# Sink probabilities copied into the zero quarters of the own and left squares, with side tiles of values, in place of sink squares

**Profile.** How to read it: one execution, slowest core, us unless ns; L and a number is a source line. 1 busy time by engine, 2 the same in 40 slices (tenths; PEclk the granted TensorE clock), 3 DMA queues, 4 the chain that set the end, 5 groups by cost and what they waited for, 6 DMA issues and landing times.

```text
span 488.1 us, 8877 instructions
## 1 busy us (share of the span) xinstructions
PE 476.9 (98%) x3310; PEld 424.9 (87%) x3310; DVE 275.4 (56%) x650; ACT 208.5 (43%) x443; POOL 227.8 (47%) x244
## 2 busy tenths in 40 slices
PE   5999999999999999999999999999999999999997
PEld 4777889889888899998888998898898998999895
DVE  6778875886675327653221366556843559443324
ACT  5898876776673431113331343123422224242210
POOL 4554552643262679305886549975313222242200
PEclk9999999999999999999999999999999999999999
DMA  5764323432301333102675224343132111221002
GB/s 184 264 196 152 109 89 119 123 126 83 109 3 50 97 123 110 50 0 60 214 240 172 66 69 126 112 131 105 43 130 85 46 44 43 104 72 64 1 0 86
DMA packets 28364, 48.81 MB, mean 100 GB/s; under 512 B 3104, under 2 KB 9248, under 8 KB 28320
## 3 DMA queue, kind: packets, MB, share of 16 engines
q1 hardware_dynamic: 28176, 48.23, 31.0%
q10 hardware_dynamic: 144, 0.00, 0.0%
HBM read 41.93 MB, written 6.29 MB: 99 GB/s over the span
## 4 chain that ended last, share of the span: by engine, by line
PE 94%; DVE 3%; ACT 1%; issue 1%; DMA 1%; DVEq 0%; ACTq 0%
PE bank L1218 26%; PE bank L1219 25%; PE bank L1220 25%; PE bank L1300 5%; PE bank L1257 4%; PE bank L1233 3%; PE bank L1234 2%; PE bank L1292 1%; PE bank L1273 1%; PE bank L1506 1%; DVE masked L969 1%; DMA par_i<-params 1%; DVE q_st L953 0%; PE bank L1265 0%; DVE q_st L958 0%
## 5 line engine op out<-in xcount | busy, mean ns | idle before, releaser
L647 POOL TENSOR_TENSOR sw_lo<-stage,sw_hi 128x512 fp32r<-128x512 f32 x32 | 44.0, 1398 | 108.4 <-ACT sw_hi L735 108.4
L772 ACT ACTIVATE probs<-masked,small 128x288 f32<-128x288 f32 (+1 forms) x96 | 49.0, 512 | 32.2 <-DVE small L969 30.2
L609 POOL TENSOR_TENSOR k_lo<-k_raw,k_hi 128x512 fp32r<-128x512 f32 x23 | 29.7, 1292 | 60.2 <-ACT k_hi L701 60.2
L1218 PE MATMUL bank<-hch_hi,wc_hi 128*128 128x512 f32 x144 | 56.4, 392 | 0.0
L1219 PE MATMUL bank<-hch_lo,wc_hi 128*128 128x512 f32 x144 | 56.4, 392 | 0.0
L1220 PE MATMUL bank<-hch_hi,wc_lo 128*128 128x512 f32 x144 | 56.0, 389 | 0.0
L969 DVE CUSTOM_DVE_ANT_0 masked<-bank,masks 128x288 f32<-128x288 f32 (+1 forms) x96 | 40.7, 426 | 22.5 <-PE bank L1234 20.0
L1233 PE MATMUL bank<-k_hi,q_st 128*128 128x288 f32 (+1 forms) x96 | 34.7, 363 | 4.3 <-DVE q_st L953 3.6
L1143 DVE TENSOR_TENSOR st<-bank,st 128x512 f32<-128x512 f32 x16 | 11.1, 692 | 49.4 <-PE bank L1220 49.4
L751 ACT ACTIVATE hch_hi<-bank 128x256 fp32r<-128x256 f32 x16 | 6.1, 384 | 64.6 <-PE bank L1220 64.6
L628 POOL TENSOR_TENSOR wc_lo<-stage,wc_hi 128x512 fp32r<-128x512 f32 x24 | 32.2, 1343 | 2.0
(11 more groups left out here) (176 smaller groups left out, 1404.0 us busy)
## 6 DMA issues: line engine op xcount, KB each, us to landing
stage<-w_c SPq DMA_DIRECT2D x36, 256.0 KB, 2.9
stage<-parked SPq DMA_DIRECT2D x32, 256.0 KB, 2.6
k_raw<-kT SPq DMA_DIRECT2D x23, 256.0 KB, 2.8
q_raw<-qT SPq DMA_DIRECT2D x23, 256.0 KB, 3.2
v_sl<-vL SPq DMA_DIRECT2D x12, 264.0 KB, 3.1
parked<-sw_raw SPq DMA_DIRECT2D x6, 512.0 KB, 4.0
outT<-out_sb SPq DMA_DIRECT2D x11, 256.0 KB, 2.2
stage<-w_sp SPq DMA_DIRECT2D x12, 192.0 KB, 2.5
```

The lines of the kernel that those rows point to most:

```text
L609: pool.tensor_tensor(k_lo[:, hs, c0:c0 + P], raw, k_hi[:, hs, c0:c0 + P], ALU.subtract).then_inc(k_ready, 1)
L647: pool.tensor_tensor(lo, staged(n), hi, ALU.subtract).then_inc(w_lo_ready, 1)
L772: act.activation(probs[:, n % N_PROB, 0:w], masked[:, n % N_MASKED, 0:w], ACT.Exp, bias=least[:, n % 8:n % 8 + 1], scale=-1.0).then_inc(ex ...
L1218: pe.matmul(out, a_hi, b_hi, start=first, stop=False, skip_group_check=skip)
```

**Old kernel.**

| | us |
|---|---|
| time, median of 3 runs (lowest to highest) | 489.25 (489.13 to 489.81) |
| the profiled execution's own time | 489.97 |
| its span in the profile | 488.1 |
| TensorE busy (share of the span) | 476.9 (98%) |
| VectorE busy | 275.4 (56%) |
| ScalarE busy | 208.5 (43%) |
| GpSimd busy | 227.8 (47%) |
| share of the engines on the chain that ended last | TensorE 94%, VectorE 3%, ScalarE 1% |

**Reference program.**

```python
def _attn_ref(q, k, v, n_sink, window):
    scores = np.matmul(q, k.transpose(0, 1, 3, 2)) / np.sqrt(D)
    pos = np.arange(S)
    is_sink = pos[None, :] < int(n_sink)
    rel = pos[:, None] - pos[None, :]
    keep = is_sink | ((rel >= 0) & (rel < int(window)))
    scores = np.where(keep, scores, -1000000000.0)
    a = np.exp(scores - np.max(scores, axis=-1, keepdims=True))
    a = a / (np.sum(a, axis=-1, keepdims=True) + 1e-09)
    return np.matmul(a, v)
...
x = _moe_ref(x=x, **moe_kwargs)
return _moe2_ref(x=x, **moe2_kwargs)
```

**Change tried.** The sink squares go, with their gather, turn, eviction, product and block matrix. A query in the first half of a tile has only zeros in the last 64 keys of its own square, and one in the second half only zeros in the first 64 keys of its left square. For tiles with sinks outside the squares, two ScalarE copies for each pair of heads (64 partitions, 2 x 32 columns each) put the 32 sink probabilities over those zeros before the pair is turned. Two side tiles of values hold, for the own square, the first 64 keys' values followed by those of the sinks, and for the left square the sinks' values in place of the first 32 keys; they are loaded for each such tile (8 loads of 128 x 1056 float32), and the value products read them where a copied square half is multiplied.

```diff
     for _m in range(N_PAIR):
         if turn_step(_m) == _step:
             TURNS.append(("pair", _m))
-            if _m % 2 and _m // 4 % NT >= 2:
-                TURNS.append(("sink", _m // 2))
     for _t in range(TILES):
         if x_turn_step(_t) == _step:
             TURNS.append(("x", _t))
 turn_index = {u: n for n, u in enumerate(TURNS)}
 
-SINK_GROUPS = [g for kind, g in TURNS if kind == "sink"]
-sink_n = {g: n for n, g in enumerate(SINK_GROUPS)}
+SIDED = [t for t in range(TILES) if t % NT >= 2]
+sided_n = {t: n for n, t in enumerate(SIDED)}
+placed_n = {m: n for n, m in enumerate(m for m in range(N_PAIR) if m // 4 in sided_n)}
...
-        vs_sl = at("vs_sl", A_VS, [2 * GV])
+        v_side = [at(f"v_side{i}", E_S + 2 * H * DV * i, [2, H * DV]) for i in range(2)]
         masked = at("masked", A_MASKED, [N_MASKED, BAND])
         probs = at("probs", A_PROBS, [N_PROB, BAND])
         p_t = at("p_t", A_PT, [N_PT, 512])
-        p_ts = at("p_ts", A_PTS, [2, P])
-        p_cat = at("p_cat", A_CAT, [P])
...
-            def load_sink_values(b):
-                if b:
-                    sp.wait_ge(valued, 4 * NT * b)
-                sp.dma_start(vs_sl[:, :], vS_in[b]).then_inc(s_vs, 16)
+            def load_side_values(t):
+                n = sided_n[t]
+                if n >= 2:
+                    sp.wait_ge(valued, 4 * SIDED[n - 2] + 4)
+                sp.dma_start(v_side[n % 2][:, :, :], vS_in[n].rearrange("p (s c) -> p s c", c=H * DV)).then_inc(s_side[n % 2], 16)
...
                     if g == 2 * NT + 3:
                         load_sink_keys(1)
-                        load_sink_values(1)
+                    if g % 2 and t in sided_n:
+                        load_side_values(t)
...
             load_qk(3)
             stage_in(1)
             stage_in(2)
-            load_sink_values(0)
...
                     before = n - N_PROB
                     group = before // 4
-                    act.wait_ge(turned, turn_index[("sink", group) if ("sink", group) in turn_index
-                                                   else ("pair", 2 * group + 1)] + 1)
+                    act.wait_ge(turned, turn_index[("pair", 2 * group + 1)] + 1)
                 act.activation(probs[:, n % N_PROB, 0:w], masked[:, n % N_MASKED, 0:w], ACT.Exp,
                                bias=least[:, n % 8:n % 8 + 1], scale=-1.0).then_inc(exped, 1)
 
-            def sinks_gather(g):
-                n, first = sink_n[g], 4 * g % N_PROB
-                act.wait_ge(exped, 4 * g + 4)
-                if n:
-                    act.wait_ge(turned, turn_index[("sink", SINK_GROUPS[n - 1])] + 1)
-                act.activation(p_cat[:, :].rearrange("p (h c) -> p h c", c=SINKS), probs[:, first:first + 4, P:P + SINKS],
-                               ACT.Copy).then_inc(gathered, 1)
+            def place_sinks(m):
+                i, first = m // 4 % NT, 2 * m % N_PROB
+                own, left = (0, P + SINKS) if i % 2 == 0 else (P + SINKS, 0)
+                pair = slice(first, first + 2)
+                act.wait_ge(exped, 2 * m + 2)
+                act.activation(probs[0:D, pair, own + D:own + D + SINKS], probs[0:D, pair, P:P + SINKS], ACT.Copy).then_inc(placed, 1)
+                act.activation(probs[D:P, pair, left:left + SINKS], probs[D:P, pair, P:P + SINKS], ACT.Copy).then_inc(placed, 1)
...
-            def sinks_out(g):
-                n = sink_n[g]
-                act.wait_ge(turned, turn_index[("sink", g)] + 1)
-                if n >= 2:
-                    act.wait_ge(valued, 2 * SINK_GROUPS[n - 2] + 2)
-                act.activation(p_ts[:, n % 2, :], tr_bank[turn_index[("sink", g)] % 2][:, 0:P], ACT.Copy).then_inc(pt_sink, 1)
...
-                if n % 4 == 3 and n // 4 in sink_n:
-                    sinks_gather(n // 4)
+                if n % 2 and n // 2 in placed_n:
+                    place_sinks(n // 2)
                 for m in range(0, N_PAIR, 2):
                     if turn_step(m) == n:
                         pair_out(m)
-                for g in SINK_GROUPS:
-                    if turn_step(2 * g + 1) == n:
-                        sinks_out(g)
...
-                if kind == "sink":
-                    pe.wait_ge(pt_sink, sink_n[m] + 1)
...
                 for head in (2 * m, 2 * m + 1):
                     pe.wait_ge(exped, head + 1)
+                    if m in placed_n and head % 2 == 0:
+                        pe.wait_ge(placed, 2 * placed_n[m] + 2)
                     for c, _ in blocks(m // 4):
                         ins = pe.transpose(tr_bank[n % 2][:, at_:at_ + P], probs[:, head % N_PROB, c:c + P], ident[:, :])
                         at_ += P
                 ins.then_inc(turned, 1)
-
-            def turn_sinks(g):
-                n = turn_index[("sink", g)]
-                wait_turn_bank(n)
-                pe.wait_ge(gathered, sink_n[g] + 1)
-                pe.transpose(tr_bank[n % 2][:, 0:P], p_cat[:, :], ident[:, :]).then_inc(turned, 1)
...
-                sinks_first = ("sink", g) in turn_index
-                if sinks_first and m % 2 == 0:
-                    if g % 2 == 0 and t % NT == 2:
-                        pe.wait_ge(s_vs, 16 * (t // NT + 1))
-                    pe.wait_ge(pt_sink, sink_n[g] + 1)
-                    pe.matmul(bank[:, 0:GV], p_ts[:, sink_n[g] % 2, :], vs_sl[:, GV * (g % 2):GV * (g % 2) + GV],
-                              start=True, stop=False, skip_group_check=True)
+                n = sided_n.get(t)
+                if n is not None and m % 4 == 0:
+                    pe.wait_ge(s_side[n % 2], 16 * (n // 2 + 1))
                 at_ = 0
                 for head in (2 * m, 2 * m + 1):
                     h, place = head % H, head % 4
-                    for _, slot in blocks(t):
+                    cols = slice(DV * h, DV * h + DV)
+                    for block, (_, slot) in enumerate(blocks(t)):
                         for half in (0, 1):
                             rows, own = slice(64 * half, 64 * half + 64), slice(at_ + 64 * half, at_ + 64 * half + 64)
-                            ins = pe.matmul(bank[rows, DV * place:DV * place + DV], p_t[:, m % N_PT, own],
-                                            v_sl[:, slot, DV * h:DV * h + DV], start=not sinks_first and m % 2 == 0 and at_ == 0, stop=False,
-                                            skip_group_check=True)
+                            sided = n is not None and block != half
+                            v = v_side[n % 2][:, 1 - block, cols] if sided else v_sl[:, slot, cols]
+                            ins = pe.matmul(bank[rows, DV * place:DV * place + DV], p_t[:, m % N_PT, own], v,
+                                            start=m % 2 == 0 and at_ == 0, stop=False, skip_group_check=True)
                         at_ += P
                 ins.then_inc(valued, 1)
...
-                        if ("sink", m // 2) in turn_index and m % 2:
-                            turn_sinks(m // 2)
...
-    sink_v = np.zeros((B, 4, SINKS, 2, 4, DV), np.float32)
-    for h in range(H):
-        sink_v[:, h % 4, :, h // 4, h % 4, :] = v_one[:, h, 0:SINKS, :]
+    v_tiles = v_one.reshape(B, H, NT, P, DV).transpose(0, 2, 3, 1, 4)
+    sides = np.zeros((B, NT - 2, P, 2, H, DV), np.float32)
+    sides[:, :, 0:D, 0] = v_tiles[:, 2:, 0:D]
+    sides[:, :, D:D + SINKS, 0] = v_tiles[:, 0:1, 0:SINKS]
+    sides[:, :, 0:SINKS, 1] = v_tiles[:, 0:1, 0:SINKS]
+    sides[:, :, D:P, 1] = v_tiles[:, 1:-1, D:P]
...
-        "vS": sink_v.reshape(B, P, 2 * GV),
+        "vS": sides.reshape(B * (NT - 2), P, 2 * H * DV),
```

More of the change, by code:

```diff
@@ L316, in build @@
         s_first_k, s_first_q = sem("first_keys_loaded"), sem("first_queries_loaded")
-        s_ks, s_vs = sem("sink_keys_loaded"), sem("sink_values_loaded")
+        s_ks, s_side = sem("sink_keys_loaded"), [sem(f"side_values_loaded{i}") for i in range(2)]
         s_v = [sem(f"v_loaded{i}") for i in range(3)]
@@ L323, in build @@
         scored, masked_ready, exped = sem("scored"), sem("masked_ready"), sem("exped")
-        gathered = sem("sink_columns_gathered")
+        placed = sem("sinks_placed")
         turned = sem("turned")
-        pt_act, pt_dve, pt_sink = sem("pt_by_scalar"), sem("pt_by_vector"), sem("pt_sinks")
+        pt_act, pt_dve = sem("pt_by_scalar"), sem("pt_by_vector")
         valued, sums_done, rsum_done, x_nat_ready = sem("valued"), sem("sums_done"), sem("rsum_done"), sem("x_natural_ready")
```

**After the run.** Change in run time: -0.69%.

The changed kernel takes 486.19 us (median of 5, 485.58 to 486.91) against 489.81 us (489.13 to 490.86) for the kernel before in the same comparison: a ratio of 0.9931, 95% interval 0.9921 to 0.9942. That is 3.6 us faster, where 8 us were forecast and 484.8 us was the upper end of the range.

The account below looks back on a forecast made before the run. TensorE was taken as the attention's limit, busy 48.88 and 50.00 of 50 us in two stretches. From 489.25 us, 10.4 saved on TensorE and 2.5 given back for ScalarE made 481.3; stated 481.2 us, range 478.3 to 484.8.

Parts of the forecast that it names:

- TensorE's saving: Attention, TensorE: one sink transpose (0.11 us) and one sink product (0.54 us) fewer in each of 16 groups, 10.4 us.
- ScalarE's price: Attention, ScalarE: four copies a group, 1.04 us, for gather and eviction: 0.46 us more, about 2.5 us of gain lost.
- the forecast's first stretch: First 50 us attention stretch, many sink tiles: ScalarE would need 44.1 of the 44.8 us kept if all is saved.
- the second stretch: Second 50 us attention stretch, many sink tiles: ScalarE would need 39.8 of 44.8 us.
- The stages behind just move forward: Stages behind the attention: they should just move forward, with all 10.4 us on the path that sets the end.
- The loads of the side tiles: Attention, DMA: added traffic, but DMA's share is only 0.41 and 0.23; no load waits longer than the values' load ahead.
- The way to a slower end that the forecast named: First stretch: copies cost 0.5 us each, ScalarE needs 51.7 us and becomes the limit, turns wait; about 491 us, no chance given.

**Why the prediction was wrong.**

The main cause of the small gain: the change took about 9 us of work off TensorE but put more on ScalarE than it freed there, and in the first batch ScalarE became the limit. Without the copies the kernel took 480.55 us, with them 486.19; with the same copies written to a tile that nobody reads, and no wait for them, 486.30.

**TensorE's saving was real, and priced a little high.** It was forecast as 16 groups at 0.65 us, one turn and one product each, 10.4 us. From the last transpose of a pair to the first value product it was 0.65 us with the sink product and is 0.20 us without, so the product was worth 0.45 us and not the 0.54 us from its start to the next one's; with 0.11 us for the turn that is 8.9 us. With the copies left out, the last attention output was turned 10.63 us earlier than before, but part of that is waiting that ended: TensorE stood idle 1.40 us between 20 and 60 us before, and 0.24 us without the copies. In the second batch, where TensorE was full before and after, the change gained 4.4 us, nearly all of the 4.5 us that eight groups are worth.

**ScalarE's price was the step that failed.** The forecast took four copies of 0.26 us a group against 0.58 us of gather and eviction freed, 0.46 us more, and 2.5 us of gain lost to it. The copies cost 5.6 us. The durations were right (257 and 253 ns). But an instruction's duration is not what it takes from its queue. In this kernel ScalarE mostly starts the next instruction before the last one's end in the profile: 442 ns after the start of a 536 ns exponential, 216 ns after that of the 310 ns gather, 158 ns after that of the 261 ns eviction. The Trainium skill, Perfetto Trace Analysis, Optimizing Scalar/DVE Operations, gives ScalarE an access overhead of about 93 ns on SBUF and says that a profiled instruction shows about twice that, since the half for the write's acknowledgement overlaps with the next instruction. The 94 ns of overlap of the exponential and of the gather agree; the eviction reads PSUM, for which the section gives 51 ns, and overlapped by 103. The copies had no such overlap: 281 and 278 ns from start to start, and 126 ns more because the first waits for the exponential just ahead. By starts a group pays 2 x 685 ns and frees 500 (342 for the gather with its own wait, 158 for the eviction): 0.87 us more, not 0.46. Eight groups are 6.96 us instead of 3.7. Added to the 40.37 us that ScalarE was busy in the forecast's first stretch (30 to 80 us) that is 47.3, an estimate, above the 44.8 us that the forecast left it; so the stretch could not shrink so far. In the second stretch (100 to 150 us) 36.07 + 6.96 = 43.0 of 44.8 still fits. Measured, the first batch gained 0.3 us and the second 4.4; without the copies they gained 6.0 and 4.8.

**A mean over a stretch hid its full part.** ScalarE was busy 40.37 of 50 us in the first stretch before, but 27.46 of 32 between 28 and 60 us, where it also splits the first weights. The changed kernel has 30.08 of 32 there, and TensorE, at 29.57, waits for it. Of the chain of work that ended last, ScalarE's exponentials have the largest part between 28 and 60 us after the change (21.0%), where TensorE's value products had it before (16.9%).

**"The stages behind just move forward" was wrong too, by 1.1 us.** The attention's end moved by 5.2 us, the first spatial product by 4.0. ScalarE's order has the spatial weights' splits ahead of evictions that TensorE needs, and the fourth of those weights was loaded behind the bias, whose load waits for the last attention output. This weight's load was issued 5.2 us earlier, too, but took 4.61 us to land instead of 3.14; ScalarE sat 4.40 us at it (2.93 before) and TensorE 0.87 us behind ScalarE. Why the load took longer is open. With the bias loaded later, so that this load no longer waits for the attention, the kernel took 484.45 us, and the shift of 5.4 us at the attention's end arrived whole at the spatial products.

**The rivals.** The loads of the side tiles were no cost: without them 486.81 us. The way to a slower end that the forecast named was half right: copies of 0.5 us each make ScalarE the limit, and turns wait for it. ScalarE did become the limit, at 0.34 us a copy with the wait (685 ns a pair), but the turns' wait for the copies cost nothing. It can cost: with the copies one step later ScalarE got 126 ns a pair back, yet the kernel took 496.64 us, since the turns then waited 11.1 us for the copies. What stays open is why copies of 64 partitions give no overlap. One of 128 partitions with the same columns did (163 ns from start to start, kernel 481.80 us), so it is not the length; and they gave none when written to another tile, so it is not the tile. Whether it is the part of the partitions or the change from one part to another was not tried.

**What to carry to other kernels.**

Price an instruction on an engine with a full queue by the distance from its start to the next one's, with the wait on its own predecessor, and not by its duration; the small copies on half the partitions cost more here than their duration shows. Before work is moved to the second busiest engine, look for the fullest part of the stretch: here the first 289 ns of ScalarE's time for each pair of heads cost the kernel 1.25 us and the next 396 ns cost 4.5. When a stage gets shorter, see which loads are tied to its end: one that was issued 5.2 us earlier here landed only 3.7 us earlier, and an engine's whole queue stood behind it.

**What the runs showed that was not expected.**

- A ScalarE copy of 64 partitions x 64 elements lasts 257 ns and puts off the next instruction by 281; one of 128 partitions x 64 lasts 257 and puts it off by 163.
- A ScalarE copy that waits for the 536 ns exponential just ahead of it starts 568 ns after that one's start; one that does not wait starts after 442.
- Copies one step later in ScalarE's order made the kernel 10.5 us slower than the changed one (496.64 against 486.19, ratios 1.0142 and 0.9931), with 11.1 us of TensorE's waits for them where 1.9 had been.
- The load of the fourth spatial weight took 4.61 us from issue to landing after the change and 3.14 before; after the change a 16 KB transfer on the instruction queue falls into it.
